# Layer two one step closer behind layer one in a fused two-layer kernel

### Which function is being tuned?

```python
sig = 1 / (1 + exp(-f_logit)); f = lower_bound + (1 - lower_bound) * sig
h_t = f_t * h_{t-1} + (1 - f_t) * x_t            # x1 = all h_t
h = x1 @ w_in1
g = (a0 + a1*h + a2*h**2 + a3*h**3) / (1 + |b0|*|h| + |b1|*h**2 + 1e-6)
x2 = g @ w_out1
r = maximum(x2 @ w_in2, 0)
out = (r * r) @ w_out2
```

### What was edited?

Layer two's lags go from 10 and 12 steps to 9 and 11. In a tile's second step (s = 1) the order on TensorE becomes up1, down1, down2, up2, where down1 is the previous tile's last; that down product runs the matmuls of the hi operand ahead of those of the lo operand. The rounding of x2 on ScalarE and its remainder on VectorE move from the third step to this second one, the remainder in between the first and the second operation of the numerator. At n = 10 TensorE runs up2(0) and up2(1), and ScalarE runs squares(0) after the linear parts and ahead of reciprocal(9). The copy of y moves from s = 3 to s = 2.

```diff
@@ -14,7 +14,7 @@
 Q_ONE = 1.0 + 1e-6
 
 
-LAG_DOWN1, LAG_UP2, LAG_DOWN2 = 2, 10, 12
+LAG_DOWN1, LAG_UP2, LAG_DOWN2 = 2, 9, 11
 
 LAG_RELU = LAG_UP2 + 1
 
@@ -250,11 +250,30 @@
                 need(pe, num_done, n - 1 if n <= STEPS else n)
                 up(h1_of(n), win[0][:2], x1, s, width(t)).then_inc(up1_done, 1)
 
+            def down1_last(n):
+
+                t, s = divmod(n, STEPS)
+                tok = width(t)
+                for part, weights in enumerate(((0, 1), (0,))):
+                    if part == 0:
+                        pe.wait_ge(g1hi_done, n + 1)
+                    else:
+                        g1lo_wait(pe, n)
+                    for c in range(GC):
+                        for d in range(KD):
+                            for i in weights:
+                                last = nc.tensor.matmul(y1[:, d, 0:tok], wout[0][i][:, GC * s + c, d * P:(d + 1) * P], g1[part][:, n % 2, c, 0:tok],
+                                                        start=False, stop=part == 1 and c == GC - 1)
+                last.then_inc(down1_done, 1)
+
             def down1(n):
                 t, s = divmod(n, STEPS)
                 weight_wait(1, n)
                 if s == 0:
                     need(pe, x2lo_ready, t)
+                if s == STEPS - 1 and t:
+                    down1_last(n)
+                    return
                 g1lo_wait(pe, n)
                 down(y1, wout[0][:2], g1, s, n % 2, width(t)).then_inc(down1_done, 1)
 
@@ -288,8 +307,13 @@
                     order = ((up1, 0), (down1, LAG_DOWN1 + 1))
                 if n == STEPS + 1:
                     order = ((up1, 0), (down1, LAG_DOWN1 + 1), (down1, LAG_DOWN1))
-                if n > GROUPS:
-                    order = ((down1, LAG_DOWN1), (up2, LAG_UP2), (down2, LAG_DOWN2))
+                if n == STEPS + 2:
+                    order = ((up1, 0), (up2, LAG_UP2 + 1), (down1, LAG_DOWN1), (up2, LAG_UP2))
+
+                if n % STEPS == 1 and n > STEPS + 1:
+                    order = ((up1, 0), (down1, LAG_DOWN1), (down2, LAG_DOWN2), (up2, LAG_UP2))
+                if n > GROUPS + 1:
+                    order = ((up2, LAG_UP2), (down2, LAG_DOWN2))
                 for stage, lag in order:
                     if layer1(n - lag):
                         stage(n - lag)
@@ -391,25 +415,27 @@
                 t, s = divmod(n, STEPS)
                 if n == GROUPS:
                     reciprocal(n - 1)
-                if n == GROUPS + 2:
-                    x2_round(t - 1)
-                if s == 2 and 0 <= t - 1 < TILES - 1:
-                    x2_round(t - 1)
-                if layer1(n - LAG_RELU):
+                if layer1(n - LAG_RELU) and n > STEPS + 2:
                     squares(n - LAG_RELU)
                 if layer1(n):
                     linear_parts(n)
+                if n == STEPS + 2:
+                    squares(0)
+                if s == 1 and 1 < t <= TILES:
+                    x2_round(t - 1)
                 if s == 7 and t + 1 < TILES:
                     x1_round(t + 1)
                 if layer1(n - 1) and n < GROUPS:
                     reciprocal(n - 1)
+                if n == STEPS + 1:
+                    x2_round(0)
                 if n == 0 or STEPS <= n + 1 < len(pieces):
                     round_piece(n + 1 if n else STEPS - 1)
                 if n == 0:
                     exp_gate(1, 0)
                 if s == 1 and t + 1 < TILES:
                     exp_gate(t + 1, 1)
-                if s == 3 and 0 <= t - 2 < TILES - 2:
+                if s == 2 and 0 <= t - 2 < TILES - 2:
                     y_copy(t - 2)
                 if s == 4 and t + 1 < TILES:
                     affine_gate(t + 1, 0)
@@ -457,6 +483,8 @@
                 dve.wait_ge(lin_done, n + 1)
                 dve.wait_ge(abs_done, n + 1)
                 nc.vector.tensor_tensor(lin, lin, h, ALU.mult).then_inc(cubic_done, 1)
+                if n % STEPS == 1 and n > STEPS + 1:
+                    x2_rest(n // STEPS - 1)
                 nc.vector.scalar_tensor_tensor(out=q, in0=q, scalar=b0_abs, in1=h, op0=ALU.add, op1=ALU.mult).then_inc(signed_done, 1)
                 dve.wait_ge(cubic_done, n + 1)
                 nc.vector.scalar_tensor_tensor(out=p, in0=lin, scalar=a_coef[1], in1=h, op0=ALU.add, op1=ALU.mult).then_inc(num_done, 1)
@@ -509,8 +537,6 @@
 
             for n in range(GROUPS + LAG_DOWN2):
                 t, s = divmod(n, STEPS)
-                if s == 2 and 0 <= t - 1 < TILES:
-                    x2_rest(t - 1)
                 if layer1(n):
                     numerator(n)
                 if s == 7 and t + 1 < TILES:
@@ -524,8 +550,12 @@
                         scan(t + 1, s - 5)
                     if s == 7:
                         keep_state(t + 1)
+                if n == STEPS + 1:
+                    x2_rest(0)
                 if LAST <= n - LAG_RELU < GROUPS:
                     g2_rest(n - LAG_RELU)
+                if n == GROUPS + 1:
+                    x2_rest(TILES - 1)
             dve.wait_ge(y_half[1], 1)
             dve.wait_ge(y_stored, 16 * (TILES - 1))
             nc.vector.tensor_copy(y_sb[:, 1, :], y2[:, 1, :]).then_inc(y_last[1], 1)
```

### Where does the old version spend its time?

One profiled execution on the slowest core, in us unless ns is written; L12 is line 12 of the kernel. 1 busy time (PEld: TensorE's weight loads), 2 busy tenths in 40 slices (PEclk: granted clock), 3 DMA queues, 4 the chain that ended last, 5 costly groups with the idle time before them and its releaser, 6 DMA issues.

```text
span 1108.7 us, 12085 instructions
## 1 busy us (share of the span) xinstructions
PE 1055.2 (95%) x4608; PEld 875.5 (79%) x4608; DVE 976.0 (88%) x818; ACT 886.4 (80%) x894; POOL 246.4 (22%) x108
## 2 busy tenths in 40 slices
PE   3757999999999999999999999999999999999998
PEld 2546887888888888888888888888888888888887
DVE  7997999999999999899899899899999999887722
ACT  6766987878878887888888788888888887878664
POOL 1323341212122221212121222212121222212000
PEclk9888999999999999999999999999999999999999
DMA  9100000000001001001000000000000100000000
GB/s 328 46 19 20 1 19 20 17 10 29 20 9 29 20 10 29 1 20 38 1 20 21 19 20 20 20 20 20 20 20 10 29 20 1 1 20 0 1 20 20
DMA packets 16601, 27.83 MB, mean 25 GB/s; under 512 B 1185, under 2 KB 6049, under 8 KB 16545
## 3 DMA queue, kind: packets, MB, share of 16 engines
q1 hardware_dynamic: 15856, 25.80, 7.3%
q10 hardware_dynamic: 688, 1.28, 0.3%
HBM read 20.84 MB, written 6.23 MB: 24 GB/s over the span
## 4 chain that ended last, share of the span: by engine, by line
PE 85%; DVE 10%; issue 3%; ACT 2%; DMA 0%; POOL 0%; DVEq 0%; ACTq 0%
PE h L221 43%; PE y L221 42%; DVE p_sb L462 2%; DVE lin_sb L459 2%; DVE g_hi L469 1%; DVE q_sb L471 1%; DVE gate_sb L428 1%; DVE p_sb L478 1%; ACT q_sb L364 1%; DVE g_lo L480 0%; DVE relu_sb L475 0%; DVE hid_sb L434 0%; ACT lin_sb L362 0%; DVE x_lo L447 0%; DMA gate_sb<-f_logit_dram 0%
## 5 line engine op out<-in xcount | busy, mean ns | idle before, releaser
L561 POOL TENSOR_TENSOR g_lo<-relu_sb,g_hi 128x1024 fp32r<-128x1024 f32 (+1 forms) x85 | 203.4, 2393 | 708.4 <-ACT q_sb L364 694.1
L221 PE MATMUL h<-x_hi,win_hi 128*128 128x512 f32 (+1 forms) x768 | 301.6, 393 | 32.2 <-DVE x_lo L502 16.1
L221 PE MATMUL y<-g_hi,wout_hi 128*128 128x512 f32 (+1 forms) x768 | 301.2, 392 | 18.2 <-POOL g_lo L554 14.4
L221 PE MATMUL h<-x_lo,win_hi 128*128 128x512 f32 (+1 forms) x768 | 300.3, 391 | 0.0
L221 PE MATMUL h<-x_hi,win_lo 128*128 128x512 f32 (+1 forms) x768 | 300.2, 391 | 0.0
L221 PE MATMUL y<-g_lo,wout_hi 128*128 128x512 f32 (+1 forms) x768 | 300.2, 391 | 0.0
L221 PE MATMUL y<-g_hi,wout_lo 128*128 128x512 f32 (+1 forms) x768 | 299.9, 391 | 0.0
L346 ACT ACTIVATE relu_sb<-h 128x1024 f32<-128x1024 f32 (+1 forms) x96 | 97.8, 1018 | 142.1 <-PE h L221 124.9
L221 PEld LDWEIGHTS h<-x_hi,win_hi 128*128 128x128 f32 x768 | 146.6, 191 | 63.5 <-issue 21.1
L221 PEld LDWEIGHTS y<-g_hi,wout_hi 128*128 128x128 f32 x768 | 145.9, 190 | 50.8 <-issue 16.6
L459 DVE TENSOR_TENSOR lin_sb<-lin_sb,h 128x1024 f32<-128x1024 f32 (+1 forms) x96 | 115.2, 1200 | 70.4 <-ACT q_sb L364 70.3
(11 more groups left out here) (42 smaller groups left out, 957.7 us busy)
## 6 DMA issues: line engine op xcount, KB each, us to landing
gate_sb<-f_logit_dram SPq DMA_DIRECT2D x22, 256.0 KB, 2.6
hid_sb<-x_dram SPq DMA_DIRECT2D x11, 512.0 KB, 3.8
out_dram<-y_sb SPq DMA_DIRECT2D x10, 512.0 KB, 2.8
wout_raw<-moe_w_out_dram SPq DMA_DIRECT2D x8, 512.0 KB, 10.1
win_raw<-moe_w_in_dram SPq DMA_DIRECT2D x6, 512.0 KB, 9.2
win_raw<-moe_w_in_dram ACTq DMA_DIRECT2D x2, 512.0 KB, 6.9
out_dram<-y_sb SPq DMA_DIRECT2D x2, 256.0 KB, 2.0
hid_sb<-x_dram SPq DMA_DIRECT2D x1, 448.0 KB, 7.1
```

What stands on the lines that cost most here:

```text
L221: last = nc.tensor.matmul(dst, w[wi], m[mi], start=start and i == 0, stop=stop and i == 2)
L561: nc.gpsimd.tensor_tensor(lo, act2, hi.bitcast(F32), ALU.subtract).then_inc(g2lo_done, 1)
```

### What were the times without the change?

| | before |
|---|---|
| median of 3 runs | 1110.44 us |
| profiled execution, its own time | 1110.56 us |
| its span in the trace | 1108.7 us |
| granted TensorE clock, mean | 0.984 |
| PE busy | 1055.2 us (95%), 4608 matmuls |
| DVE busy | 976.0 us (88%) |
| ACT busy | 886.4 us (80%) |
| POOL busy | 246.4 us (22%) |
| PE busy from 300 to 500 us | 200.00 us |
| PE busy from 104 to 112, and from 112 to 120 us | 6.78 and 6.36 us |

### What was predicted before the run?

The prediction took TensorE to bound the kernel from the ramp on. Its terms, -0.5 us for the ramp, +0.5 for the steady tiles and +0.1 for the end, came to next to nothing: 1110.4 us, range 1108.3 to 1112.3.

### What happened to the run time?

The kernel now needs 0.55% more time.

| | before | changed |
|---|---|---|
| median of 5 runs | 1110.56 us | 1116.11 us |
| range | 1110.18 to 1111.62 us | 1115.4 to 1118.85 us |
| span of the profiled execution | 1108.7 us | 1114.0 us |
| PE busy | 1055.2 us | 1058.3 us |

The ratio is 1.0055 (95% interval 1.0038 to 1.0072): the change makes the kernel slower by about half a per cent.

The account below looks back on a forecast made before the run.

Parts of the forecast that it names:

- The end gets the same work and a wait of 0.1 to 0.2 us: After layer one's last products: work unchanged, one added wait of 0.1 to 0.2 us, entered in the sum as +0.1.
- 4.9 - 3.9 = 1.0 us, less a slowed VectorE write or so, 0.5 us: Ramp: 4.9 us of layer-two products done ahead, less a quotient 3.9 us later and a slowed write; gain 0.5 us.
- the term of the slowed write: Ramp: a VectorE write or so runs slower, reducing the gain from 1.0 to 0.5 us.
- VectorE's pace, and not TensorE's, sets the wait for the x_lo of tile two: Ramp: VectorE runs without a gap from 110 to 173 us, so it sets this 2.3 us wait, which the change delays.
- The steady tile, 0 to 0.1 us each and 0.5 us together: Steady tiles: the split of x2 fits by 0.1 us; cost 0 to 0.1 us in each of 11, 0.5 us together.
- The rival named for slower: Steady tiles: the split misses by 0.3 us in every tile, 1113.5 us; chance of slower 0.18.
- The rival named for faster: Ramp: two 2.4 us VectorE writes fall elsewhere, squares delay less, 2.5 us come back, 1107.9 us; chance of faster 0.17.

### Why was the prediction wrong?

The forecast was 1110.4 us, range 1108.3 to 1112.3, no change as the likeliest case. The kernel took 1116.11 us, 5.5 us more than before. (Measured again it took 1115.72 us, 5.1 us more.) The main cause is that the shorter lag takes away layer-two work that covered waits in two places outside the steady tiles: after layer one's last up product (2.4 us) and in the ramp, the first steps in which layer two runs, through queueing behind the first squares and a collision of VectorE with GpSimd (2.2 us net).

- **"The end gets the same work and a wait of 0.1 to 0.2 us": wrong, and the largest miss.** The end lost 2.4 us. Before, the order behind layer one's last down product was up2, down2, up2, down2 and so on. With the lag of 9 it is down2, up2(88), up2(89), down2. The split of the last x2 waits behind three activations on ScalarE (it starts 0.7 us later than in the kernel where it goes first) and then behind a remainder on VectorE, and TensorE waits 0.62 us. Then up2(89) waits 1.11 us for the relu of up2(88), since both write one buffer and no product stands between them. The forecast priced the split alone and did not go through the order of the products behind it. With the split moved ahead of the squares and the second product in another buffer, the kernel took 1113.04 instead of 1115.72 us, and 2.3 us less as well where the ramp was edited too (1112.4 against 1114.71 us).
- **The ramp, "4.9 - 3.9 = 1.0 us, less a slowed VectorE write or so, 0.5 us" of gain (4.9 us of products done ahead, 3.9 us of a later quotient): the delay was right, the term of the slowed write, 0.5 us, was mis-sized; it measured 2.8 us.** The quotient behind the first squares came 4.7 us later where 3.9 was forecast, 0.6 of which stood there before the ramp. But its write took 2.49 us instead of 1.28, because GpSimd, whose remainder of a weight piece now stood behind the squares, worked beside it; the forecast had not followed the squares to GpSimd. TensorE then waited 2.07 us, and its granted clock was 0.75 and 0.82 in the next two stretches of 4 us, where it had been 1.00. So the ramp lost 2.2 us net. With only that GpSimd operation moved back to the time at which it ran before (109.86 us), the kernel took 1113.28 us, TensorE waited 0.86 us, the clock stayed at 1.00 in both stretches, and the ramp gained 0.6 us, beside the 1.0 us that the forecast has without a slowed write.
- **VectorE's pace, and not TensorE's, sets the wait for the x_lo of tile two: right.** The wait is 2.2 us, as before, although TensorE had one more up and one more down product behind it: VectorE starts that x_lo 7.3 us later (173.33 for 165.99 us).
- **The steady tile, 0 to 0.1 us each and 0.5 us together: right.** The linear part of step 95 is 0.23 us further behind than that of step 20. In the tile that was looked at, the split ends at 543.64 us and its product starts at 543.88 us.
- **The rival named for slower was the wrong one.** It priced a split that misses in every tile, 1113.5 us. The loss came from the two edges. The rival named for faster did not come either: the two VectorE writes of 2.4 us beside GpSimd that it wanted gone are still there (2.40 and 2.37 us).
- **A first reading of the result fell too.** VectorE's idle 4.06 us behind the late reciprocal looked like the cause of the ramp's loss. With the reciprocal put ahead of the squares the idle time went, and the kernel still took 1114.71 us: the squares, now later, pushed GpSimd's two operations on top of two VectorE operations (3.03 and 3.27 us for 1.28 and 1.23) and made the first down product of layer two wait 1.88 us for its weight piece. With the idle time left in and only the collision gone, more came back, 2.4 us for 1.0.

With all of these edits the kernel with the shorter lag takes 1111.07 us, against 1110.43 us for the kernel before (ratio 1.0002, 0.9992 to 1.0011), so within that interval, which reaches 1.2 us, nothing of the loss is left. Some of its executions are 2 us longer than others, and why stays open.

### What carries over to other kernels?

When a software pipeline is made one step shorter and its steady state has no waits before and after, what remains is at the two edges, so write out the order of the products there, one by one, for both kernels: two products that share a buffer with nothing between them are a wait. Follow the queue of every engine that a moved operation passes through, the helper that was idle before included; here moving back one 2.4 us operation on GpSimd that the change had delayed by 7 us gave 2.4 us, while taking away 4 us of idleness on VectorE gave 1.0 us and brought new collisions. An idle time in front of a late operation isn't yet the price: ask what would have stood there otherwise.

### What did the runs show of the hardware?

In these traces VectorE operations that read two operands from SBUF don't share their time with GpSimd, they wait for it. In the kernel with the reciprocal ahead of the squares, beside a GpSimd subtraction that ended at 119.35 us one ended at 120.44, and beside the next, which ended at 122.66, one ended at 123.74, each 1.1 us after GpSimd's end, about its usual duration. GpSimd's second operation in turn took 3.35 us instead of 2.42. An operation with one operand in PSUM isn't slowed. In the changed kernel the operation at 137.83 us, which reads `h` in PSUM, keeps its 1.28 us beside GpSimd, and the one at 140.21 us, with both operands in SBUF, takes 2.07:

```profile
136.67 2.14 POOL L591 TENSOR_TENSOR g_lo<-relu_sb,g_hi 128x896 fp32r<-128x896 f32 x1 [7.56 <-ACT q_sb L388]
138.77 2.42 POOL L568 TENSOR_TENSOR wout_lo<-wout_raw,wout_hi 128x1024 fp32r<-128x1024 f32 x1
...
137.83 1.28 DVE L488 SCALAR_TENSOR_TENSOR q_sb<-q_sb,coef,h 128x1024 f32<-128x1024 f32 x1
...
140.21 2.07 DVE L497 SCALAR_TENSOR_TENSOR g_hi<-p_sb,coef,r_sb 128x1024 fp32r<-128x1024 f32 x1
```

The Trainium skill, "SBUF — State Buffer", section "Who interferes with whom", states that a VectorE instruction with two SBUF inputs contends with a GpSimd instruction that reads SBUF, and one with at most one SBUF input, outside VectorE's two-port modes, does not. These rows agree, 2.07 us against 1.28.

A wait on TensorE costs a little more than its idle time: behind it the second matmul starts 0.34 us after the first (1062.35 to 1062.69), where matmuls of 512 columns otherwise follow at 0.23 us.
